# Loading expert weights in chained 512 KB quarters in a fused attention and mixture-of-experts kernel

## The chip, the cores and the metric

The kernel runs on one core of a Trainium2 chip. The metric is the device time of one execution in microseconds, the median of several runs; lower is better.

## What is computed

Sparse attention (each query keeps its 32 highest scores) over 4 x 8 heads of 576 tokens, followed by a mixture of 8 experts, of which each of the 2304 tokens takes two. The change touches the experts only:

```python
def _moe_ref(x, w_gate, w_noise, noise, w1, w2):
    logits = x @ w_gate
    noise_scale = np.log1p(np.exp(x @ w_noise))
    noisy_logits = logits + noise_scale * noise
    top2 = np.argpartition(-noisy_logits, 2, axis=1)[:, :2]
    ...
    for e in range(E):                       # 8 experts
        for k in range(2):
            mask = top2[:, k] == e
            ...
            h = np.maximum(x[mask] @ w1[e], 0.0)          # w1[e]: 512 x 1024, f32
            out[mask] += top2_w[mask, k, None] * (h @ w2[e])   # w2[e]: 1024 x 512, f32
```

## The kernel before

Attention comes first, up to about 665 us: 16 pairs of heads in 144 blocks of 128 query rows, with the scores on TensorE, the selection of the highest 32 on VectorE, and exponentials and copies on ScalarE. Its result x is written to HBM. A routing stage then sorts the tokens by expert into tiles of 128 slots. There are 43 tiles (`MAXT`), in the order of the experts; an expert fills five of them here, and what is left at the end is padding.

**The expert phase** runs once per tile n, on all engines at once:

- GpSimd (POOL) issues three row transfers of 256 KB each, by row numbers from a table: the gather of x rows into `xin` (line 515), the gather of what `out` already holds for these tokens into `prev` (line 526), and the scatter of the finished rows `y_sb` into `out` (line 535). They stand in one instruction stream: `gather(n+3)`, `scatter(n)`, `gather_prev(n+1)`. The scatter waits for VectorE's `y_sb(n)`. `gather_prev(n+1)` waits until the scatter of tile n has landed, as the same token may be in both tiles. `gather(n+4)` stands behind it and waits for TensorE's transposes of tile n+2 or n+3 as well.
- TensorE (PE) runs `turn_h(n)` (transposes of the hidden rows into `ps_s`, line 1210), `hidden_of(n+1)` (x times w1 into `ps_h`, line 1199, 24 matmuls), `turn_x(n+2)` (transposes of `xin` into `ps_x`, line 1182) and `results_of(n)` (hidden times w2 into `ps_o`, line 1225, 24 matmuls). Each f32 product is made of three matmuls on parts: high x high, low x high, high x low.
- ScalarE (ACT) makes the high parts (`hh` line 727, `xh` line 702) and `hidden` with the ReLU (line 708). VectorE (DVE) makes the low parts (`hl` line 986, `xl` line 965) and y_sb = ps_o * weight + prev (line 1001).

**The weights.** `raw1` and `raw2` hold one expert's w1 and w2 in f32, 2 MB each. In the first tile of an expert ScalarE rounds the next expert's raw weights into the high parts in `W` (`hi_weights`, line 697, four pieces), and VectorE subtracts these to get the low parts (`lo_weights`, line 932). I call this stage an opening. `W` has two sets, used in turn. `lo_ready[0]` tells that raw1 is free, `lo_ready[1]` that raw2 is. SyncE (SP), which has nothing else to issue in this phase, loads the next expert in a register loop (lines 398 to 403): it waits for `lo_ready[0]`, issues raw1 as one DMA, waits for `lo_ready[1]`, issues raw2 as one DMA. Both add 16 to `w_in`, and ScalarE waits for 32 per expert before it converts. So the raw weights for expert e+1 are loaded from the opening in which those of e were converted, and converted in the opening after. The loads of the second expert begin ahead of the first tile, and the first opening waits for them.

The first expert's weights are loaded early in the attention phase, at 36 us (lines 370 and 371), behind 18 stores of zeros and ahead of the q and k loads of the third pair, in SP's one stream.

Of the kernel before, what the change touches and what calls it, by code (L numbers as in the profile page):

```python
# [5 lines left out]
P = 128  # L6
# [19 lines left out]
def sparse_attention_moe_kernel(  # L26
# [9 lines left out]
    out: bass.AP,  # L36
):
    PAIRS, _, S = q_t.shape
    HD = v.shape[2]
    N, D = out.shape  # L40
    E = w_gate.shape[1]
# [18 lines left out]
    DC = D // P  # L60
    FC = F // P
# [40 lines left out]
    with ExitStack() as ctx, ExitStack() as phase:  # L102
        scope = ctx
        def sb(name, shape, dt=F32):
            return scope.enter_context(nc.sbuf_tensor(name, shape, dt))
# [4 lines left out]
        def sem(name):  # L110
            return ctx.enter_context(nc.semaphore(name))
# [7 lines left out]
        raw1 = sb("raw1", [P, DC, F])  # L119
        raw2 = sb("raw2", [P, FC, D])  # L120
# [151 lines left out]
        w_in = sem("w_in")  # L272
# [21 lines left out]
        def bodies(eng, body):  # L294

            for i in range(ITERS):
                body(i, i == 0, i == ITERS - 1)
# [16 lines left out]
        def weight_rows(kind, at, cols):  # L314
            return W[:, bass.ds(at, 1), kind, cols].rearrange("p a n -> p (a n)")

        def store_x(eng, pair, h):
            u = pair % 2
            row = (pair // PAIRS_B) * S
            col = (pair % PAIRS_B) * P + h * HD  # L320
            full = x_dram[row + h * HD:row + h * HD + MID * P, col:col + HD].rearrange("(c p) d -> p c d", p=P)
            half = x_dram[row + (1 - h) * MID * P:row + (1 - h) * MID * P + HD, col:col + HD]
            eng.dma_start(full, o_fin[:, u, h * (MID + 1):h * (MID + 1) + MID, :]).then_inc(x_out[u], 16)
            eng.dma_start(half, o_fin[h * HD:(h + 1) * HD, u, MID, :]).then_inc(x_out[u], 16)

        def load_raw(eng, tile, source, pair, h):
            for half in range(2):
                eng.dma_start(tile[half * HD:(half + 1) * HD, :],
                              source[bass.ds(pair, 1), h * HD:(h + 1) * HD, :].rearrange("a p s -> (a p) s"))\
                    .then_inc(first_in if pair == h == half == 0 else qk_in[h], 16)  # L330

        @block.sync
        def _(sp):
            def load_qk(pair, h):
                load_raw(sp, q_raw[h], q_t, pair, h)
                load_raw(sp, k_raw[h], k_t, pair, h)

            def load_v(pair, u):
                for h in range(2):
                    head = v[bass.ds(2 * pair + h, 1), :, :]  # L340
                    sp.dma_start(vA[u][:, h, 0:KB, 0:HD],
                                 head[:, 0:KB * P, :].rearrange("a (c p) d -> p (a c) d", p=P)).then_inc(v_in[u], 16)
                    sp.dma_start(vA[u][0:KREST, h, KB, 0:HD],
                                 head[:, KB * P:S, :].rearrange("a p d -> (a p) d")).then_inc(v_in[u], 16)


            for u in range(2):
                sp.sem_inc(x_out[u], 1)

            sp.sem_inc(qk_in[0], 32)  # L350
            for h in range(2):
                load_raw(sp, q_raw[h], q_t, 0, h)
            sp.wait_ge(ones_ready, 10)
            for u in range(2):
                load_v(u, u)
            for h in range(2):

                sp.wait_ge(qk_lo, 2 * h + 2)
                if h == 0:

                    sp.wait_ge(scores_done, DIRECT)
                load_qk(1, h)
            sp.wait_ge(zeros_ready, 1)
            sp.dma_start(x_dram[N:N + 1, :], zeros[0:1, :]).then_inc(zero_out, 16)
            for t in range(T):
                sp.dma_start(out[t * P:(t + 1) * P, :], zeros[:, :]).then_inc(zero_out, 16)
            sp.dma_start(wr[:, :, 0:E], w_gate.rearrange("(c p) e -> p c e", p=P)).then_inc(router_in, 16)
            sp.dma_start(wr[:, :, E:2 * E], w_noise.rearrange("(c p) e -> p c e", p=P)).then_inc(router_in, 16)
            sp.dma_start(noise_sb[:, :, :], noise.rearrange("(t p) e -> p t e", p=P)).then_inc(router_in, 16)
            sp.dma_start(raw1[:, :, :], w1[0].rearrange("(c p) f -> p c f", p=P)).then_inc(w_in, 16)  # L370
            sp.dma_start(raw2[:, :, :], w2[0].rearrange("(c p) n -> p c n", p=P)).then_inc(w_in, 16)

            def body(i, first, last):
                for u in range(2):
                    pair = 2 * i + u
                    if not last:
                        for h in range(2):

                            sp.wait_ge(qk_lo, 4 * (pair + 1) + 2 * h + 2)
                            load_qk(pair + 2, h)  # L380

                        sp.wait_ge(o_done, QT * (pair + 1))
                        load_v(pair + 2, u)

                    if last and u == 1:
                        for h in range(2):

                            sp.wait_ge(last_norm, 3 * h + 1)
                            store_x(sp, pair, h)
                    else:  # L390
                        sp.wait_ge(norm_done, pair + 1)
                        for h in range(2):
                            store_x(sp, pair, h)

            bodies(sp, body)

            sp.wait_ge(x_turned, 1)
            with sp.Fori(1, E) as e:

                sp.wait_ge(lo_ready[0], e)  # L400
                sp.dma_start(raw1[:, :, :], w1[bass.ds(e, 1), :, :].rearrange("a (c p) f -> p (a c) f", p=P)).then_inc(w_in, 16)
                sp.wait_ge(lo_ready[1], e)
                sp.dma_start(raw2[:, :, :], w2[bass.ds(e, 1), :, :].rearrange("a (c p) n -> p (a c) n", p=P)).then_inc(w_in, 16)


        @block.gpsimd
# [168 lines left out]
        def _(act):  # L575
# [117 lines left out]
            def hi_weights(e, at, w, half):  # L693
                raw = (raw1, raw2)[w][:, :, :].rearrange("p c n -> p (c n)")

                act.wait_ge(w_in, 32 * e + 32)
                nc.scalar.activation(weight_rows(2 * w, at, HALVES[half]), raw[:, HALVES[half]], ACT.Copy).then_inc(hi_ready, 1)

            def hi_x(n):
# [10 lines left out]
            for w in range(2):  # L710
                for half in range(2):
                    hi_weights(0, 0, w, half)
# [10 lines left out]
            def step(n, u):  # L723
                for b in range(2):

                    act.wait_ge(h_turned, 2 * n + b + 1)
                    nc.scalar.activation(hh[:, b * FH:(b + 1) * FH, :], ps_t[:, b, :].rearrange("p (c n) -> p c n", c=FH),  # L727
                                         ACT.Copy).then_inc(hh_ready, 1)
                opened = act.value_load(opens[0:1, bass.ds(n, 1)], min_val=0, max_val=1)
                with act.If(opened > 0):  # L730
                    e = act.snap(next_reg, min_val=1, max_val=E - 1)
                    if not isinstance(n, int) or n:

                        act.wait_ge(y_done, n)
                    for half in range(2):
                        hi_weights(e, e % 2, 0, half)
                if exists(n, 1):
                    relu(n + 1)
                if exists(n, 2):
                    hi_x(n + 2)  # L740
                with act.If(opened > 0):
                    e = act.snap(next_reg, min_val=1, max_val=E - 1)
                    for half in range(2):
                        hi_weights(e, e % 2, 1, half)
                    act.reg_add(next_reg, next_reg, 1)
# [531 lines left out]
```

## Time and profile before

| | us |
|---|---|
| median of 3 runs | 1259.77 |
| the runs | 1264.29, 1259.77, 1258.21 |
| the profiled execution, its own time | 1255.73 |
| its span in the profile | 1254.0 |
| TensorE busy | 1075.8 (86%) |
| VectorE, ScalarE, GpSimd busy | 860.5, 680.8, 547.4 |
| mean granted TensorE clock | 0.959 of full speed |

The page gives, over the whole span, each engine's busy time and share. All times in the rows of the trace are microseconds from the span's start, unless marked ns, and a line L697 is line 697 of the kernel. PE is TensorE, PEld its weight load, DVE VectorE, ACT ScalarE, POOL GpSimd and SP SyncE; a name with a q is the engine's instruction queue. `out<-in` names what an instruction writes and reads. For a DMA, the time to landing runs from its issue to the moment at which its semaphore tells that all data is there.

### The profile page before, as it was taken

To read this page: it belongs to the slowest core of one execution; us is meant where nothing else is said; L and a number is where in the kernel's file an instruction comes from. 1 tells how busy PE (TensorE), PEld (TensorE's weight loads), DVE (VectorE), ACT (ScalarE), POOL (GpSimd) and SP (SyncE) were. 2 spreads that over 40 slices of the span, in tenths; PEclk is the share of its full clock that TensorE was granted. 3 is DMA by queue.
4 is the path that set the end of the run, shared out by engine and by line. 5 is a ranking of instruction groups with operands and counts; after the bars stand their busy time and mean duration, and the time that the engine had idled before them with its cause. 6 is when DMAs were issued, how large, how long until landed. Compare 5 with 4: busy or idle time off the path is not lost.

```text
span 1254.0 us, 22963 instructions
## 1 busy us (share of the span) xinstructions
PE 1075.8 (86%) x6629; PEld 902.9 (72%) x6630; DVE 860.5 (69%) x2640; ACT 680.8 (54%) x1391; POOL 547.4 (44%) x608
## 2 busy tenths in 40 slices
PE   5777777888877888788884899999999999999997
PEld 3666666777666777676774678787878787888886
DVE  6999999999999999999997643333333424242121
ACT  4767778778777778787774234232323333232221
POOL 6554555554545555555530323333333434352221
PEclk9989999899899999999986899999999999999999
DMA  6702211222012210222000551515151525221110
GB/s 194 228 10 58 57 26 33 58 58 58 17 42 58 58 43 16 58 58 58 11 10 10 176 185 57 200 50 195 55 186 60 184 62 184 64 67 55 61 58 1
DMA packets 78062, 97.79 MB, mean 78 GB/s; under 512 B 47839, under 2 KB 47839, under 8 KB 77986
## 3 DMA queue, kind: packets, MB, share of 16 engines
q1 hardware_dynamic: 67346, 66.12, 17.4%
q0 software_dynamic: 10320, 30.16, 7.6%
q8 instruction: 36, 0.59, 0.2%
q10 hardware_dynamic: 320, 0.59, 0.2%
q14 instruction: 40, 0.33, 0.1%
HBM read 79.80 MB, written 20.71 MB: 80 GB/s over the span
## 4 chain that ended last, share of the span: by engine, by line
DVE 47%; PE 29%; DMA 12%; issue 7%; POOL 2%; ACT 2%; DVEq 0%; POOLq 0%; ACTq 0%; SPq 0%
DVE work L776 14%; PE ps_o L1225 14%; DVE top L790 12%; PE ps_h L1199 10%; DMA out<-y_sb,out_rows 6%; DVE fold L785 5%; DVE low L782 4%; DVE low L794 4%; DMA prev<-out,out_rows 4%; DVE fold L754 3%; DVE top L760 2%; DMA xin<-x_dram,tile_rows 2%; PE ps_s L1210 2%; DVE pick L803 2%; PE ps_x L1182 1%
## 5 line engine op out<-in xcount | busy, mean ns | idle before, releaser
L1133 PE MATMUL ps_o<-vA,pT 128*128 128x128 f32 (+3 forms) x1600 | 222.9, 297 | 121.7 <-ACT pT L641 118.9
L1133 PEld LDWEIGHTS ps_o<-vA,pT 128*128 128x128 f32 (+3 forms) x1600 | 194.7, 191 | 151.5 <-ACT pT L641 151.4
L1225 PE MATMUL ps_o<-W,hh 128*128 x688 | 224.0, 397 | 4.9 <-DVE hl L986 4.9
L1199 PE MATMUL ps_h<-W,xh 128*128 (+1 forms) x688 | 224.9, 398 | 2.3 <-DVE xl L965 2.3
L454 POOL TENSOR_TENSOR fold<-scores 128x288 int32<-128x288 int32 x144 | 120.1, 834 | 238.7 <-ACT scores L594 238.7
L1001 DVE SCALAR_TENSOR_TENSOR y_sb<-ps_o,slot_weight,prev 128x512 f32<-128x512 f32 x43 | 32.3, 751 | 227.3 <-DMA prev<-out,out_rows 115.4
L790 DVE MAX8 top<-work 128x8 f32<-128x288 f32 x432 | 174.2, 444 | 0.0
L727 ACT ACTIVATE hh<-ps_s 128x512 fp32r<-128x512 f32 x86 | 46.8, 596 | 203.9 <-PE ps_s L1210 200.0
L608 ACT ACTIVATE drop<-scores,kth 128x576 bf16<-128x576 f32 x142 | 109.4, 771 | 84.2 <-DVE kth L809 83.9
L1107 PE MATMUL ps_p<-ident,expd 128*128 128x128 f32 (+1 forms) x720 | 149.9, 294 | 3.3 <-ACT drop L608 3.3
L1225 PEld LDWEIGHTS ps_o<-W,hh 128*128 128x128 f32 x688 | 129.2, 188 | 32.6 <-issue 6.3
L1199 PEld LDWEIGHTS ps_h<-W,xh 128*128 128x128 f32 x688 | 130.2, 189 | 29.2 <-DVE xl L965 1.8
L461 POOL TENSOR_TENSOR fold<-fold 128x288 int32<-128x288 int32 x144 | 125.3, 890 | 55.7 <-DVE fold L754 55.7
L1109 PE MATMUL ps_p<-pull,drop 128*128 128x128 bf16 (+1 forms) x710 | 148.0, 234 | 0.0
L535 POOL DMA_INDIRECT out<-y_sb,out_rows x43 | 52.2, 1213 | 216.7 <-DVE y_sb L1001 207.9
L708 ACT ACTIVATE hidden<-ps_h 128x512 f32<-128x512 f32 x86 | 51.2, 596 | 156.6 <-PE ps_h L1199 156.6
L1199 PE MATMUL ps_h<-W,xl 128*128 (+1 forms) x344 | 135.2, 393 | 0.0
L1225 PE MATMUL ps_o<-W,hl 128*128 x344 | 134.2, 390 | 0.0
L1044 PE MATMUL ps_s<-split 128*128 128x288 f32 x624 | 124.1, 327 | 6.5 <-POOL split L446 6.5
L776 DVE MATCH_REPLACE8 work<-top,work 128x288 f32<-128x288 f32 x288 | 125.0, 441 | 0.0
L1107 PEld LDWEIGHTS ps_p<-ident,expd 128*128 128x128 f32 (+1 forms) x720 | 104.6, 146 | 16.6 <-ACT expd L602 3.6
L602 ACT ACTIVATE expd<-scores,neg_max 128x576 f32<-128x576 f32 x144 | 111.8, 776 | 4.7
(159 smaller groups left out, 1881.3 us busy)
## 6 DMA issues: line engine op xcount, KB each, us to landing
raw<-w SPq DMA_DIRECT2D x16, 2048.0 KB, 9.6
q_raw<-q_t SPq DMA_DIRECT2D x64, 144.0 KB, 2.9
k_raw<-k_t SPq DMA_DIRECT2D x60, 144.0 KB, 2.9
out<-zeros SPq DMA_DIRECT2D x18, 256.0 KB
vA<-v SPq DMA_DIRECT2D x32, 128.0 KB, 2.6
x_dram<-o_fin SPq DMA_DIRECT2D x32, 128.0 KB, 2.1
prev<-out,out_rows POOLq DMA_INDIRECT x43, 3.4
out<-y_sb,out_rows POOLq DMA_INDIRECT x43, 2.8
```

Of the source, the lines that this page charges most:

```text
L454: nc.gpsimd.tensor_tensor(fold[:, s % FRING, 1, :].bitcast(I32), scores[:, s % RING, 0:HALF].bitcast(I32), scores[:, s % RING, HALF:S].bit ...
L461: nc.gpsimd.tensor_tensor(fold[:, s % FRING, 1, :].bitcast(I32), fold[:, s % FRING, 1, :].bitcast(I32), fold[:, s % FRING, 0, :].bitcast(I ...
L602: nc.scalar.activation(expd[:, s % PRING, :], scores[:, s % RING, :], ACT.Exp, bias=neg_max[:, s % RING, :], scale=SCALE).then_inc(exp_rea ...
L608: nc.scalar.activation(drop[:, s % PRING, :], scores[:, s % RING, :], ACT.Relu, bias=kth[:, s % BODY, :], scale=-1.0).then_inc(drop_ready, 1)
L776: nc.vector.match_replace(work[:, a, :], top[:, s, 8 * n:8 * n + 8], work[:, a, :] if n else fold[:, s % FRING, 0, :], LOWEST).then_inc(ch ...
L790: nc.vector.max(top[:, s, 8 * n + 8:8 * n + 16], work[:, a, :]).then_inc(chain[a], 1)
L1044: mm = nc.tensor.matmul(ps[:, b, 0:HALF], qS[u][h][:, s0:s0 + P], k[:, keys], start=(n == 0), stop=(n == len(parts) - 1))
L1107: mm = nc.tensor.matmul(to, expd[:, s % PRING, keys], ident[:, :], is_transpose=True, start=True, stop=whole)
L1109: mm = nc.tensor.matmul(to, drop[:, s % PRING, keys], pull[:, :], start=False, stop=True)
L1133: mm = nc.tensor.matmul(ps_o[a:z, 0:P], pT[0:rows, s % 2, c * P + a:c * P + z], vA[u][0:rows, h, c, :], start=(c == 0), stop=(c == KB))
L1199: mm = nc.tensor.matmul(ps_h[:, b, :], x[:, c, :], w, start=(c == 0 and k == 0), stop=(c == DC - 1 and k == 2))
L1225: mm = nc.tensor.matmul(ps_y[:, :], x[:, f, :], w, start=(f == 0 and k == 0), stop=(f == FC - 1 and k == 2))
```

## The change

Each weight matrix is loaded by four DMAs of 512 KB instead of one of 2 MB: `raw1` by its four blocks of 128 rows of w1, `raw2` by four pairs of such blocks of w2. `w_in` rises by 128 per expert instead of 32, and ScalarE waits for that. For the first and the second expert the four are issued one after the other, without waits between. From the third expert on (e > 1), each quarter is issued only when its predecessor has landed; this holds for raw2's first quarter too, behind raw1's last. The register loop becomes straight code, one copy per expert.

```diff
--- before.py
+++ after.py
@@ -367,8 +367,11 @@
             sp.dma_start(wr[:, :, 0:E], w_gate.rearrange("(c p) e -> p c e", p=P)).then_inc(router_in, 16)
             sp.dma_start(wr[:, :, E:2 * E], w_noise.rearrange("(c p) e -> p c e", p=P)).then_inc(router_in, 16)
             sp.dma_start(noise_sb[:, :, :], noise.rearrange("(t p) e -> p t e", p=P)).then_inc(router_in, 16)
-            sp.dma_start(raw1[:, :, :], w1[0].rearrange("(c p) f -> p c f", p=P)).then_inc(w_in, 16)
-            sp.dma_start(raw2[:, :, :], w2[0].rearrange("(c p) n -> p c n", p=P)).then_inc(w_in, 16)
+            for c in range(DC):
+                sp.dma_start(raw1[:, c, :], w1[0, c * P:(c + 1) * P, :]).then_inc(w_in, 16)
+            for c in range(DC):
+                part = slice(c * FC // DC, (c + 1) * FC // DC)
+                sp.dma_start(raw2[:, part, :], w2[0, part.start * P:part.stop * P, :].rearrange("(c p) n -> p c n", p=P)).then_inc(w_in, 16)
 
             def body(i, first, last):
                 for u in range(2):
@@ -395,12 +398,22 @@
             bodies(sp, body)
 
             sp.wait_ge(x_turned, 1)
-            with sp.Fori(1, E) as e:
+            for e in range(1, E):
 
                 sp.wait_ge(lo_ready[0], e)
-                sp.dma_start(raw1[:, :, :], w1[bass.ds(e, 1), :, :].rearrange("a (c p) f -> p (a c) f", p=P)).then_inc(w_in, 16)
+                for c in range(DC):
+                    if c and e > 1:
+
+                        sp.wait_ge(w_in, 2 * DC * 16 * e + 16 * c)
+                    sp.dma_start(raw1[:, c, :], w1[e, c * P:(c + 1) * P, :]).then_inc(w_in, 16)
                 sp.wait_ge(lo_ready[1], e)
-                sp.dma_start(raw2[:, :, :], w2[bass.ds(e, 1), :, :].rearrange("a (c p) n -> p (a c) n", p=P)).then_inc(w_in, 16)
+                for c in range(DC):
+                    if e > 1:
+
+                        sp.wait_ge(w_in, 2 * DC * 16 * e + 16 * (DC + c))
+                    part = slice(c * FC // DC, (c + 1) * FC // DC)
+                    sp.dma_start(raw2[:, part, :], w2[e, part.start * P:part.stop * P, :].rearrange("(c p) n -> p c n", p=P))\
+                        .then_inc(w_in, 16)
 
 
         @block.gpsimd
@@ -693,7 +706,7 @@
             def hi_weights(e, at, w, half):
                 raw = (raw1, raw2)[w][:, :, :].rearrange("p c n -> p (c n)")
 
-                act.wait_ge(w_in, 32 * e + 32)
+                act.wait_ge(w_in, 2 * DC * 16 * e + 2 * DC * 16)
                 nc.scalar.activation(weight_rows(2 * w, at, HALVES[half]), raw[:, HALVES[half]], ACT.Copy).then_inc(hi_ready, 1)
 
             def hi_x(n):
```

## Rows read from the trace of the kernel before

**Rows 1.** Windows: us; busy (instructions) of PE, PEld, DVE, ACT, POOL; clock; DMA share; GB/s.

```profile
1029.00:1093.00 64.00, 61.99 (x302) 51.22 (x301) 22.26 (x24) 21.18 (x29) 23.78 (x25) 1.00 0.37 121
1093.00:1157.00 64.00, 64.00 (x317) 53.33 (x316) 24.37 (x27) 22.17 (x31) 24.31 (x26) 1.00 0.19 58
```

**Rows 2.** Waits of TensorE, 740 to 1093: us in total, times, longest us.

```profile
PE ps_x L1182 <- DMA xin<-x_dram,tile_rows: 8.0, 6, 1.5
PE ps_o L1225 <- DVE hl L986: 3.7, 5, 1.1
```

**Rows 3.** Chain that ended last, 700 to 1254: start, us, what.

```profile
750.15 5.49 PE ps_h L1199 x24
...
1069.60 5.49 PE ps_h L1199 x24
...
1131.03 5.49 PE ps_h L1199 x24
```

**Rows 4.** Chain through one opening, 770 to 810, then TensorE's timeline there.

```profile
780.58 8.96 DMA prev<-out,out_rows
...
789.65 0.76 DVE y_sb L1001
...
791.26 9.24 DMA out<-y_sb,out_rows
...
802.94 3.89 DMA xin<-x_dram,tile_rows
...
793.51 0.49 PE L1225 MATMUL ps_o<-W,hh 128*128 x1 [0.59 <-DVE hl L986]
...
806.87 0.66 PE L1182 MATMUL ps_x<-ident,xin 128*128 128x128 f32 x4 [1.28 <-DMA xin<-x_dram,tile_rows]
```

**Rows 5.** The last opening: POOL and DVE timelines; landing of prev's gathers, of y_sb's scatters.

```profile
1100.04 2.82 POOL L526 DMA_INDIRECT prev<-out,out_rows  x1 [0.27 <-POOL out_rows L524]
...
1105.86 0.75 DVE L1001 SCALAR_TENSOR_TENSOR y_sb<-ps_o,slot_weight,prev 128x512 f32<-128x512 f32 x1 [0.68 <-PE ps_o L1225]
...
DMA to landing us min/median/max: 3.4/3.5/5.2
...
DMA to landing us min/median/max: 2.6/2.8/4.0
```

**Rows 6.** Load of raw1: issue, landing (this one, the fastest); packets, MB, share.

```profile
782.63 0.37 SPq L401 DMA_DIRECT2D raw<-w  x1
...
DMA to landing us min/median/max: 9.0/9.0/9.0
...
DMA to landing us min/median/max: 7.9/7.9/7.9
...
q1 hardware_dynamic: 100, 0.41, 101.4%
...
q0 software_dynamic: 29, 0.12, 28.8%
```

**Rows 7.** Chain, 695 to 745, and TensorE's timeline in the first opening.

```profile
705.59 10.00 DMA raw<-w
...
726.88 10.36 DMA out<-y_sb,out_rows
...
743.08 0.66 PE L1182 MATMUL ps_x<-ident,xin 128*128 128x128 f32 x4 [1.54 <-DMA xin<-x_dram,tile_rows]
```

**Rows 8.** Timelines: an issue of SP in straight code; ScalarE's next conversion.

```profile
63.59 0.59 SPq L341 DMA_DIRECT2D vA<-v  x1
...
839.48 3.72 ACT L697 ACTIVATE W<-raw 128x2048 f32 x2 [0.34 <-issue]
```

**Rows 9.** Timelines at the start: SP's issues, ScalarE's reading of q.

```profile
36.63 1.56 SPq L370 DMA_DIRECT2D raw<-w  x1
...
41.35 1.57 SPq L328 DMA_DIRECT2D q_raw<-q_t  x2
...
69.19 0.68 ACT L614 ACTIVATE split<-q_raw 128x576 fp32r<-128x576 f32 x1
```

## The prediction

> **What bounds the kernel now.** The change acts on the expert phase, from about 696 us to the end, so I first ask what TensorE loses there. The windows of two stretches of equal length say it at once [rows 1]: in 64 us that hold one pair of weight loads TensorE is busy 61.99 us, in the next 64 us, which hold an opening but no load any more, 64.00 us; the granted clock is 1.00 in both. An opening is the first tile of an expert, in which ScalarE and VectorE convert the next expert's weights; there are seven, and the last has nothing left to load. So it is the loads that cost time, not the conversion. TensorE's waits between 740 and 1093 us are two lines only: six waits of 8.0 us in all for a gather of x, five waits of 3.7 us in all for `hl` on VectorE [rows 2]. The chain gives the price with the matmuls' restarts in it: from the hidden product at 750.15 to the one at 1069.60, five openings of five tiles each, are 319.45 us; the same five tiles without a load take 1131.03 - 1069.60 = 61.43 us [rows 3]. 319.45 - 5 x 61.43 = **12.3 us**, 2.46 per opening.
>
> Why a weight load stops TensorE is read from the chain through one opening [rows 4]. POOL's three row transfers run one behind the other: gather of `prev`, (y_sb on VectorE), scatter of `out`, gather of `xin`. Beside the 2 MB loads they take 8.96, 9.24 and 3.89 us. In the opening without loads the same ones, slowed only by VectorE's weight work, take at most 5.2 (prev) and 4.0 us (scatter), and an undisturbed gather 3.5 [rows 5]. The extra is d = 3.7 + 5.2 + 0.4 = 9.3 us. Now the chain without any of it: prev is issued at 780.58, y_sb can start 1105.86 - 1100.04 = 5.82 us later (it then waits for TensorE, not for prev) [rows 5], at 786.4; scatter 1.61 later; 4.0 to land; 802.94 - 800.50 = 2.45 to xin's issue; 3.5 to land: 798.0. TensorE wants xin at 806.87 - 1.28 - 0.59 = 805.0, its two waits taken off. So there is 7.0 us of slack, plus 0.6 that prev may be late before y_sb notices: **the stall is what the three delays exceed 7.6 us by**. With 9.3 that is 1.7, against 1.28 + 0.59 = 1.87 in the rows. The 0.59 has the same root: y_sb, late by 3.3 us, pushes a 2.3 us weight subtraction before `hl`.
>
> How a load delays them: the load issued at 782.63 [rows 6] has the 16 DMA engines to itself (0.41 MB in one us, 101%), and the first packets of POOL's queue appear only at 787 to 788, with 29% of them [rows 6], though prev was issued at 780.58 and, with 2.82 us for its issue as in rows 5, stood in the queue at 783.4. They wait while a large load is in front.
>
> **The change, part by part.** (1) Third to eighth expert, chained quarters. Once a predecessor has landed, 0.52 MB are in flight instead of 2.10. At 0.41 MB per us [rows 6] a chunk holds the engines 1.3 us, then they are free until the next one is issued and starts. A POOL transfer that meets one loses about 1.3 us; bounds are 0 (it falls in a pause) and the 5.2 measured beside a whole load. I take 1.3, because a chunk that has been moved cannot be waited for. Three of them: 3.9, under 7.6. So both waits of an opening go, and with them the 12.3 us of five openings. What is late next is y_sb by about 0.7 us, which the slack covers: `hl` then comes free 2.6 us sooner than now, and needs only 0.6.
>
> The first opening is a sixth: its scatter at 726.88 takes 10.36 us beside the third expert's load, and TensorE waits 1.54 us at 743.08 [rows 7]. With 4.0 + 1.3 us the scatter lands 5 us sooner, so that goes too: 1.5, plus 0.2 for the restart = **1.7 us**.
>
> What the chain itself costs: each quarter waits on SP for the landing of the one before. Bounds for one are 2.6 us (the fastest transfer of 256 KB, a scatter) [rows 5] and 9.0 (a whole load) [rows 6]; I take 7.9 - 1.57/0.41 = 4.1 us, the least disturbed whole load less the data it no longer carries, since the issue path is the same. Eight are 33 us, some 35 with POOL's transfers between them, where now there are two whole loads of 9 to 10 us. Behind the waiting instruction on SP stand only the next quarters: in this phase SP issues nothing else. Who waits for the end is ScalarE: raw is wanted at 839.48 for a chain begun at 782.63, so 56.9 us are there [rows 6, 8], 7.1 per quarter. Every load has such a tile run before it, as each expert has five tiles. Cost nothing, with over 20 us of cover; without it each us would be one of ScalarE and then of TensorE. The waits on w_in count quarters that can't overtake one another, so a chained wait is exact.
>
> The trace says the loads in quarters stay hidden. The Trainium skill (DMA: Bandwidth & Descriptors, section on measured bandwidth) speaks against the edit: batch to at least 1 MiB to get 75% of peak, and by its GpSimd fit of 2.0 us plus bytes over 436 GB/s a quarter would take an estimated 3.2 us, 26 per expert. By that too the loads end before ScalarE asks.
>
> (2) Second expert, quarters at once. Here the load is on the critical path: w2's, issued at 705.59, lands 10.00 us later, and only then does ScalarE convert, which it does before relu(1) and xh(2) [rows 7]. The same bytes pass; SP issues four instructions for one. Slow bound: the last is issued 3 x 0.59 = 1.8 us later (an issue of SP's unrolled code [rows 8]) and all of it shows: +1.8. Fast bound: smaller transfers may start moving data sooner; the fastest whole load took 7.9 [rows 6], so 2.1 sooner, all of which might show: -2.1. Between them, with data behind data either way, I take **0**.
>
> (3) First expert, eight issues for two at 36 to 38 us. Six more, at 0.59 [rows 8] to 1.56 us [rows 9], are 3.5 to 9.4 us of SP. The q load behind them, at 41.35, moves to 51 at the latest; ScalarE reads it at 69.19 [rows 9], and a whole weight load in front of it adds the 9 to 10 us seen above. Nothing. (4) The register loop becomes straight code and each wait its constant: fewer instructions on SP, hidden by the same cover. ScalarE's changed constant costs nothing.
>
> **Sum.** 12.3 + 1.7 + 0 = 14.0 us off. The profiled execution took 1255.7 us (span 1254.0), 4.0 under the median of the three runs; the stalls are absolute, so I subtract from the median: 1259.8 - 14.0 = **1245.8 us**.
>
> **Rivals.** (A) *The wait of a POOL transfer does not shrink with the load.* It could belong to any meeting with SP's queue, not to the bytes in front. The Trainium skill (same page, Queues, rings and completion order) says that an engine round-robins between queue rows packet by packet; by that the size of a load would not matter. What it would do here: chunks are in flight for 33 us and not 20, so all three transfers meet one. At a mean delay of 2.5 us the slack of 7.6 is used up; at 3.1 the stall is today's (9.3); at 4.5, the mean of prev's and scatter's now, they make 13.5, a stall of 5.9 against 1.7 per opening, 4.2 x 6 = 25 us slower, 1285. It decides at 3.1 us. Against it: no POOL packet for the first 3 us of the load while the engines ran at 101%, and shared engines only after [rows 6]; packet turns from the start would have shown otherwise. 6%.
>
> (B) *Part of it.* Mean delays of 2.5 to 3.1 us, because a transfer meets two chunks or the second late step piles on: half the stall stays, 7 us off, 1252.8. For it: scatter holds d = 5.2, the larger part, and is slow itself under VectorE's weight work (4.0 against 2.8 in the median [rows 5]). Against: the pauses. 10%.
>
> (C) *The loads are late.* If a quarter took 8 us, the chain would be 64 us against 56.9: 7 us of ScalarE, and so of TensorE, six times, 42 - 14 = 28 slower, 1288. It decides at 7.1 us per quarter, over my 4.1 by far. 2%.
>
> (D) *Nothing changes*: the stall has a second cause right behind (x_turned releases POOL's next gather, VectorE's subtraction stands before hl). The last opening, with all of these and no wait of TensorE in 64 us [rows 1], speaks against it. 4%: 1259.8.
>
> **How the numbers follow.** My forecast, all six stalls gone, gets 78%. Its own range is -2.1 to +1.8 around 1245.8, widened by some 2 for medians of few runs (the three shown span 6): 1240 to 1250. To hold 8 in 10 with the middle of (B): **1240 to 1253**. A measurement of this kernel tells about 0.5% (6.3 us) from no change. Faster by more: 78 and most of (B), 0.86. Same: the rest of (B), (D) and a little of (A), 0.07. Slower: most of (A), (C), 0.07.
>
> **What would show it.** Right: in the changed profile scatter and prev in openings land in at most 5.5 to 6.5 us, TensorE's waits for xin and hl between 740 and 1093 us are gone or under 1 us, five openings take about 307 us, raw's transfers land in some 4 us, and raw is ready 15 us or more before ScalarE asks. The second expert's w2 still lands about 10 us after its first issue. Wrong: row transfers still at 8 to 9 us (A), ScalarE waiting for raw after 760 us (C), or the step from 696 to 724 us longer by more than 2 us.

## The result and the profile after

| | before | changed |
|---|---|---|
| median of 11 runs, us | 1265.74 | 1251.11 |
| lowest and highest, us | 1258.07, 1276.81 | 1241.31, 1259.08 |
| ratio, 95% interval | | 0.9904 [0.9876, 0.9932] |
| profiled execution: its time, its span | 1255.73, 1254.0 | 1249.64, 1247.9 |
| start of the experts (first transposes of x) | 695.00 | 701.44 |
| from there to the end of the span | 559.0 | 546.5 |

The change is 0.96% faster, by its interval 8.6 to 15.6 us of the 1259.8 from which I had subtracted 14.0. The two profiles differ by only 6.1 us in span, and the last two lines say why: the expert phase became 12.5 us shorter, and the attention phase, which the change hardly touches, was 6.4 us longer in this execution; the experiments show why.

The windows of two stretches of 64 us in the changed kernel; the first holds a pair of weight loads, the second an opening without loads and the start of the padding (columns as in [rows 1]):

```profile
1035.00:1099.00 64.00, 64.00 (x313) 53.23 (x312) 24.70 (x25) 22.88 (x30) 26.08 (x27) 1.00 0.38 126
1099.00:1163.00 64.00, 64.00 (x317) 53.30 (x316) 17.55 (x25) 14.96 (x27) 19.74 (x28) 1.00 0.20 64
```

TensorE is busy all the time beside a load now, where [rows 1] had 61.99. The chain that ended last (start, us, what) shows 25 tiles, five openings among them:

```profile
756.12 5.49 PE ps_h L1212 x24
...
1063.45 5.49 PE ps_h L1212 x24
```

307.33 us, against 319.45 in [rows 3] and 307.15 for five times the stretch without a load. The waits of TensorE, 690 to 1093 us (us in total, times, longest), show that both lines of [rows 2] are gone; what is left belongs to the start of the phase:

```profile
PE ps_x L1195 <- DMA xin<-x_dram,table: 4.3, 1, 4.3
PE ps_h L1212 <- DVE xl L978: 1.4, 1, 1.4
```

One opening, by POOL's timeline and the landings of prev, of the scatter and of xin in this order, answers to [rows 4]:

```profile
786.59 2.81 POOL L539 DMA_INDIRECT prev<-out,out_rows  x1 [0.27 <-POOL out_rows L537]
...
794.08 2.24 POOL L548 DMA_INDIRECT out<-y_sb,out_rows  x1 [1.45 <-DVE y_sb L1014]
...
802.06 1.00 POOL L528 DMA_INDIRECT xin<-x_dram,tile_rows  x1 [0.27 <-POOL tile_rows L526]
...
DMA to landing us min/median/max: 5.8/5.8/5.8
...
DMA to landing us min/median/max: 5.5/5.5/5.5
...
DMA to landing us min/median/max: 5.3/5.3/5.3
```

prev lands in 5.8 us (8.96 before), the scatter in 5.5 (9.24), xin in 5.3 (3.89). Over the same transfers without a load (5.2, 4.0, 3.5, [rows 5]) that is 0.6 + 1.5 + 1.8 = 3.9 us where it was 9.3. And the loads: the page's group, SP's issues and ScalarE's next conversion.

```profile
raw<-w SPq DMA_DIRECT2D x64, 512.0 KB, 3.8
...
788.50 10.83 SPq L408 DMA_DIRECT2D raw<-w  x4
...
802.33 13.18 SPq L415 DMA_DIRECT2D raw<-w  x4
...
843.20 3.72 ACT L710 ACTIVATE W<-raw 128x2048 f32 x2 [0.34 <-issue]
```

A quarter lands 3.8 us after its issue (forecast 4.1). The chain runs from 788.50 to 802.33 + 13.18 us for the last issue plus a landing, about 819, and ScalarE asks at 843.20: 24 us of cover.

### The profile page after: what moved, and what is told of

The parts are those of the page before. It is cut to its first block, busy times and chain, and to the rows that moved or that the text cites. A ratio compares the mean times of both kernels' runs of the same rounds, so it can differ in the third digit from the quotient of the medians.

```text
span 1247.9 us, 22973 instructions
## 1 busy us (share of the span) xinstructions
PE 1080.8 (87%) x6629; PEld 909.8 (73%) x6630; DVE 868.1 (70%) x2640; ACT 681.3 (55%) x1391; POOL 547.6 (44%) x608
## 4 chain that ended last, share of the span: by engine, by line
DVE 47%; PE 45%; issue 5%; ACT 1%; POOL 1%; DMA 1%; DVEq 0%; SPq 0%; POOLq 0%; ACTq 0%
PE ps_h L1212 19%; PE ps_o L1238 19%; DVE work L789 14%; DVE top L803 12%; DVE fold L798 5%; DVE low L795 4%; DVE low L807 4%; PE ps_s L1223 3%; DVE fold L767 3%; DVE top L773 2%; DVE pick L816 2%; PE ps_x L1195 2%; DVE kth L822 1%; PE ps_o L1146 1%; PE ps_p L1247 0%
## 5 line engine op out<-in xcount | busy, mean ns | idle before, releaser
L1146 PE MATMUL ps_o<-vA,pT 128*128 128x128 f32 (+3 forms) x1600 | 227.4, 301 | 122.9 <-ACT pT L654 119.2
L1146 PEld LDWEIGHTS ps_o<-vA,pT 128*128 128x128 f32 (+3 forms) x1600 | 199.0, 195 | 152.7 <-ACT pT L654 152.6
L548 POOL DMA_INDIRECT out<-y_sb,out_rows x43 | 52.2, 1215 | 227.0 <-DVE y_sb L1014 218.3
L978 DVE TENSOR_TENSOR xl<-ps_x,xh 128x512 fp32r<-128x512 f32 x43 | 29.7, 690 | 161.6 <-ACT xh L715 161.6
```

The lines of the kernel that those rows point to most:

```text
L1146: mm = nc.tensor.matmul(ps_o[a:z, 0:P], pT[0:rows, s % 2, c * P + a:c * P + z], vA[u][0:rows, h, c, :], start=(c == 0), stop=(c == KB))
```

## The experiments

All are edits of the changed kernel unless said otherwise. "Stretch" is from the first transposes of x to the end of the span. "From tile 4" is the part of it behind the fifth turn of the hidden rows, where the clock stood at 1.00 in the profiles (but in the last tile, and in sixteenths, where it was 0.89 in the mean) and which holds five of the six openings with loads. "Slow picks" are executions of VectorE's `pick` that take about 0.8 us instead of 0.19; they are explained below.

| kernel | ratio to before, interval | start, us | stretch | from tile 4 | slow picks of 72 |
|---|---|---|---|---|---|
| before | | 695.0 | 559.0 | 492.6 | 20 |
| before_again | one run, 1259.57 us | 701.0 | 556.9 | 492.0 | 29 |
| changed | 0.9904 [0.9876, 0.9932] | 701.4 | 546.5 | 480.5 | 33 |
| no_chain | 0.9898 [0.9836, 0.9961] | 702.0 | 546.8 | 480.6 | 31 |
| halves | 0.992 [0.9886, 0.9954] | 707.9 | 547.6 | 480.6 | 38 |
| first_whole | 0.988 [0.9813, 0.9946] | 709.5 | 544.6 | 480.5 | 42 |
| no_loads | one run, 1251.76 us | 705.5 | 544.5 | 480.5 | 37 |
| halves_at_once | one run, 1247.28 us | 699.0 | 546.6 | 482.7 | 27 |
| eighths_at_once | one run, 1260.19 us | 710.4 | 548.1 | 482.1 | 42 |
| sixteenths | one run, 1375.72 us | 702.3 | 671.7 | 605.8 | 31 |
| second_whole | 0.9927 [0.9891, 0.9964] | 698.2 | 545.1 | 480.6 | 26 |
| second_chained | one run, 1268.4 us | 709.3 | 557.4 | 480.6 | 41 |
| two_sems | 0.9895 [0.9842, 0.9948] | 701.9 | 543.8 | 480.6 | 30 |
| pick_alone | 0.9724 [0.9687, 0.9761] | 683.0 | 546.7 | 480.6 | 4 |
| pick_before | 0.9854 [0.9826, 0.9883] | 688.5 | 557.9 | 492.1 | 6 |
| pick_changed | 0.9751 [0.9727, 0.9776] | 687.4 | 546.2 | 480.5 | 8 |
| pick_no_chain | 0.9745 [0.9723, 0.9767] | 688.4 | 545.9 | 480.5 | 8 |
| pick_two_sems | 0.9748 [0.973, 0.9767] | 683.0 | 546.2 | 480.6 | 2 |

### Is it the chain, or the size of the pieces?

**no_chain.** Both waits between quarters taken out.

```diff
-                    if c and e > 1:
-                        sp.wait_ge(w_in, 2 * DC * 16 * e + 16 * c)
...
-                    if e > 1:
-                        sp.wait_ge(w_in, 2 * DC * 16 * e + 16 * (DC + c))
```

> The quarters of every expert are issued at once, with no wait between them; all else as in the changed kernel. Read from the first transposes of x to the end of the span, which is 559.0 us in the kernel before and 546.5 in the changed one. Theory 1 (a row transfer waits for the bytes in front of it): 2 MB stand in front again, scatters and gathers in openings take 8 to 9 us, TensorE waits for xin about 1.3 us and for hl about 0.6 us per opening, the stretch is 558 to 560 us and the total within 0.3% of the kernel before. Theory 2 (the size of one DMA decides, as the engines turn to another queue between DMAs): the row transfers stay under 6 us and the stretch stays at 546 to 548 us, about 1% faster than before.

Theory 1, that of my prediction, falls: from tile 4 it takes 480.6 us, as with the chain. Theory 2 has the time right, but not its condition: the row transfers take 6.5 to 7.6 us, not under 6. In one opening: TensorE's last wait (as in the changed kernel), SP's four issues of a matrix, packets, MB and share of SP's queue 1 to 2 us behind the load's issue, of both queues 4 to 5 us behind it, and the landings of prev and of the scatter:

```profile
PE ps_h L1206 <- DVE xl L972: 1.4, 1, 1.4
...
789.36 1.76 SPq L405 DMA_DIRECT2D raw<-w  x4
...
q1 hardware_dynamic: 73, 0.30, 95.4%
...
q0 software_dynamic: 62, 0.20, 57.2%
...
q1 hardware_dynamic: 47, 0.15, 38.9%
...
DMA to landing us min/median/max: 7.6/7.6/7.6
...
DMA to landing us min/median/max: 6.5/6.5/6.5
```

2 MB stand in the queue after 1.76 us, yet POOL's packets take 57% of the engines' time 4 us behind the issue, and have the engines again at 7 and at 12 us. prev lands in 7.6, the scatter in 6.5: delays of 2.4 + 2.5, and 0.1 for xin, are 5.0 us in sum, under the slack of 7.6.

**halves** and **halves_at_once.** From the third expert on, two halves for each matrix, chained and at once. The edit of the second:

```diff
-                for c in range(DC):
-                    if c and e > 1:
-                        sp.wait_ge(w_in, 2 * DC * 16 * e + 16 * c)
-                    sp.dma_start(raw1[:, c, :], w1[e, c * P:(c + 1) * P, :]).then_inc(w_in, 16)
+                pieces = DC if e == 1 else 2
...
+                for c in range(pieces):
...
+                        rows = slice(c * DC // pieces, (c + 1) * DC // pieces)
+                        sp.dma_start(raw1[:, rows, :], w1[e, rows.start * P:rows.stop * P, :].rearrange("(c p) f -> p c f", p=P)).then_inc(w_in, 16)
```

> From the third expert on, 1 MB halves chained instead of 512 KB quarters. Theory 1: a half holds the engines for 1.05/0.41 = 2.6 us, three row transfers lose at most 7.7 us against a slack of 7.6, so TensorE stalls 0 to 0.5 us per opening and the stretch from the first transposes to the end is 546.5 to 549.5 us. If any meeting with a load costs the same whatever its size (the rival A), quarters would not have helped; a delay that grows faster than the size would show as 553 us or more.

> From the third expert on, two 1 MB halves per matrix, issued at once without a wait. The run with quarters at once kept the whole gain, so theory 1 in its first form (all bytes that stand in front count) fell. Theory 3: a row transfer waits only for the load that the engines are on, and gets its turn at the boundary between two loads, chained or not. A half lasts 2.6 us, so prev and the scatter lose 2.5 to 3.8 us each, 5 to 7.6 in sum against a slack of 7.6: TensorE waits under 0.3 us per opening in steady state. If 2 MB in front at once count after all, the stall of 1.9 us per opening is back.

Chained, prev, scatter and xin land in 7.4, 4.0 and 3.8 us, a sum of delays of 2.5 (2.5 to 4.0 in the five openings, where the chained quarters have 3.2 to 3.9), and nothing is lost. Theory 1 had 7.7 for this, so a chained piece of twice the size does not cost twice the delay. At once they land in 8.7, 8.0 and 3.4: a sum of 7.5 against the slack of 7.6, and from tile 4 on 2.2 us are lost in five openings, 0.4 each (0.3 had been expected at most). TensorE no longer waits for xin there, which fits the slack of 7.6 us; what it loses goes with `hl` (0.35 us at 794.69), the second late step of the prediction, which hangs on prev's delay alone. So the slack for xin ends somewhere between 7.5 us and the 9.3 of whole loads, beside which TensorE waits 1.28 us.

**eighths_at_once.** The same with eight pieces of 256 KB.

> From the third expert on, eight 256 KB pieces per matrix, issued at once. Theory 3 (a row transfer gets its turn at the next boundary between two loads): prev, issued just ahead of a load, gets its turn after at most one more piece of 0.6 us, and lands in 6 us or less, the scatter in 5 or less, where quarters at once gave 7.6 and 6.5. Rival theory 4 (the turn comes after a fixed amount that the engines have already taken on, about 1 MB): the same 7.6 and 6.5 as with quarters. TensorE's waits stay away in both, the stretch after the fifth turn of hidden is 480.5 us.

Neither theory holds as put. prev lands sooner, in 6.5 us instead of 7.6, which speaks for turns at boundaries, but the scatter takes 6.5 as with quarters, a gather of xin 9.0, and TensorE waits twice for xin, 0.9 us in all. From tile 4 on 1.6 us are lost, though the delays of the three transfers that I add up are 1.3 + 2.5 + 0.2 = 4.0 us, far under the slack: the sum leaves out the other gather of xin, issued between prev's and the scatter at 798.85, and it is the landing of that one, at 807.86, that TensorE waits for at 807.90. More and smaller pieces at once are not better than quarters. What decides when POOL's packets get the engines stays open. The Trainium skill (DMA: Bandwidth & Descriptors, Queues, rings and completion order) has an engine round-robin between queues packet by packet, several descriptors to a packet; the trace agrees in that POOL gets its share amid SP's loads (57% of the engines' time in no_chain's row above). How much later than undisturbed its transfers land, from 0.6 us (prev beside chained quarters) to 5.5 (that gather of xin), is from these runs.

**no_loads.** The loop of the loads runs for the second expert only, and ScalarE waits for a constant.

```diff
-            for e in range(1, E):
+            for e in range(1, 2):
...
-                act.wait_ge(w_in, 2 * DC * 16 * e + 2 * DC * 16)
+                act.wait_ge(w_in, 2 * DC * 16 * (1 if isinstance(e, int) and e == 0 else 2))
```

> Leaves out the weight loads from the third expert on, so these experts compute with the second one's weights. The floor of what the loads can cost: if the chained quarters are fully hidden, the stretch from the first transposes of x to the end is 546.5 us as in the changed kernel, within 0.5; if they still cost something (rival B), it is shorter by 1 to 7 us.

From tile 4 it takes 480.5 us: the quarters are hidden wholly, there is nothing left to gain in the five openings. The 2 us by which its stretch is shorter than the changed kernel's are there already at the second turn of hidden, 26.6 us behind the start against 29.1; the first load that is missing would have been issued only about then (the changed kernel issues it at 728.29, 26.9 us behind its start). They go with the clock (below).

No run loads whole matrices in straight code, so the end of the register loop is not tested by itself. halves_at_once, which is straight code too, has prev and the scatter at 8.7 and 8.0 us, near the 9.0 and 9.2 of whole loads, and loses time again; that argues for the size of the pieces, and against the loop.

**sixteenths.** Chained pieces of 128 KB, to price rival (C).

> From the third expert on, chained pieces of 128 KB, 32 per expert. Rival C priced on purpose: a piece lands 2.2 to 2.8 us after its issue, so a chain takes 32 x 2.7 = 86 us against the 57 that ScalarE leaves it. ScalarE then waits for raw at every opening from the third on, and an expert takes some 8 + 86 = 94 us instead of 61.5: 150 to 200 us slower than the changed kernel in all. If a piece took under 1.8 us, nothing would be lost.

ScalarE's waits for raw (us in total, times, longest) and the page's group for the pieces:

```profile
ACT W L719 <- DMA raw<-w: 135.3, 7, 24.2
...
raw<-w SPq DMA_DIRECT2D x192, 128.0 KB, 2.2
```

A piece lands in 2.2 us, sooner than I put it, so the loads are late by less than expected: 126 us slower in span than the changed kernel. The mechanism of (C) exists, and a queue of small pieces in a chain runs into it.

### The other parts of the change

**first_whole** and **second_whole.** The first, or the second expert is loaded as before. Of the first's edit, w1's part; w2's and the counts that are waited for go with it.

```diff
-            for c in range(DC):
-                sp.dma_start(raw1[:, c, :], w1[0, c * P:(c + 1) * P, :]).then_inc(w_in, 16)
+            sp.dma_start(raw1[:, :, :], w1[0].rearrange("(c p) f -> p c f", p=P)).then_inc(w_in, 16)
```

> The first expert's two matrices are loaded by one DMA each, as before; the rest as in the changed kernel. In the changed kernel's profile the stage ahead of the experts is 6.4 us longer than in the profile of before (first transposes of x at 701.4 against 695.0 us). If the six more issues at 36 us cause that, this kernel starts its experts at 695 +- 1 us and is 0.5% faster than the changed one, 1.5% faster than before. If it is a difference from one execution to the next, the start lies anywhere in 690 to 705 us and the ratio to before is that of the changed kernel, 0.990 within 0.003. The stretch behind it is 546.5 us in either case.

> Only the second expert's two matrices are loaded by one DMA each, as before; the others as in the changed kernel. Forecast: no difference. In the changed kernel ScalarE's first conversion begins 9.5 us after the issue of the second w2, before 10.2: if the quarters did that, it is 10.2 +- 0.2 here and TensorE's next hidden product starts up to 0.7 us later; total like the changed kernel, ratio to before 0.990 within 0.004. If quarters issued at once cost time here (+1.8 was the bound), the conversion would begin sooner than 9.5 us.

first_whole starts its experts at 709.5 us, the latest but one, so the six issues at 36 us are not what made the start later. second_whole begins its first conversion at 718.90, 10.1 us behind its issue of w2 at 708.80 (9.5 with quarters), and its stretch is 545.1 us, between those of the others. The quarters of the second expert bring 0.6 us for ScalarE at most, and nothing that shows at the end.

**second_chained.** The condition e > 1 goes, so the second expert's quarters are chained too.

> The second expert's quarters are chained like the others. Its w2 then takes four steps of about 3.9 us, the first one behind w1's last: ScalarE's first conversion begins 15 to 17 us after lo_ready instead of 9.5, and TensorE waits for relu(1): the stretch from the first transposes of x is 5 to 8 us longer than the changed kernel's 544.5 to 546.5. If the chain costs nothing even here, it is unchanged.

SP's issues of w2, ScalarE's first conversion, and TensorE's wait for it:

```profile
725.45 11.21 SPq L415 DMA_DIRECT2D raw<-w  x4
...
740.15 3.71 ACT L710 ACTIVATE W<-raw 128x2048 f32 x2 [15.01 <-DMA raw<-w]
...
PE ps_s L1223 <- ACT hidden L721: 8.7, 1, 8.7
```

The conversion begins 14.7 us behind the first issue of w2, and that issue itself came later, behind the chain of w1. TensorE waits 8.7 us for hidden, and the stretch is 10.9 us longer than the changed kernel's, 13 longer than those in which the clock rose alike (544.5); 5 to 8 had been expected. I had left out w1's part of the chain, and the clock: behind that wait TensorE's granted clock is 0.50 from 739 to 751 us, and of the 13 us, 8.7 are there at the second turn of hidden (35.1 us behind the start, 26.4 in first_whole), and 4 more at the third (52.2 against 39.5). This is what the exception for the second expert is for.

**two_sems.** w2's quarters count on a semaphore of their own.

```diff
-                act.wait_ge(w_in, 2 * DC * 16 * e + 2 * DC * 16)
+                act.wait_ge((w_in, w2_in)[w], DC * 16 * e + DC * 16)
```

> The changed kernel with a semaphore of its own for w2's quarters, so that ScalarE's conversion of w1 waits for w1 alone. In the first opening ScalarE then need not wait for the second expert's w2 ahead of relu(1) and xh(2): its wait for raw (2.2 us) and TensorE's only later wait (1.4 us for xl) go, 1 to 1.5 us less than the changed kernel in the stretch from the first transposes of x, which is 544.5 us where the clock stays at 1.00 behind its rise: 543 to 543.5. If the wait only moves behind the first w1 conversion (w2's landing before its own conversion), TensorE's wait stays over 1 us. The total can't show it (0.1%).

ScalarE's wait for raw is gone. The stretch is 543.8 us, 0.7 less than in first_whole and no_loads, whose clock behaved alike. The wait of 1.4 us for xl stayed: it is the one at 703.97, in the very first tile, which I had taken for a later one. So some half of the expected gain is there.

### Why the attention phase differed

**before_again.** The kernel before, profiled once more.

> The kernel before, profiled once more. In the profiles so far the start of the experts (first transposes of x) lies between 695.0 and 709.5 us and goes with the number of the 72 executions of VectorE's pick that take about 0.8 us instead of 0.19: 20 in the profile of before, 26 to 43 in the eight of changed kernels. If that is chance from one execution to the next, this one lies among them, with 25 to 40 slow ones and a start of 698 to 707 us; if the change causes it, it is 695 us with about 20 again. Behind the start 559 us and the twelve waits of TensorE in either case.

It starts the experts at 701.0 us, as the changed kernel did. The profile I had predicted from was the fastest execution of all of before, by 10 us under the median of the 11 runs. Its waits of TensorE, 746 to 1100 us, are those of [rows 2], a little shorter:

```profile
PE ps_x L1182 <- DMA xin<-x_dram,tile_rows: 6.0, 5, 1.4
PE ps_o L1225 <- DVE hl L986: 3.4, 5, 0.9
```

What varies is VectorE's `pick` (line 803 before), which takes 0.19 or 0.8 us. Timelines of before, where it was fast, and of first_whole, where it was slow, at the same place, and the line that groups all 72 (ns, min, median, max):

```profile
304.33 1.80 POOL L461 TENSOR_TENSOR fold<-fold 128x288 int32<-128x288 int32 x2 [1.14 <-DVE fold L754]
...
304.54 0.19 DVE L803 TENSOR_TENSOR pick<-top,low 128x34 f32<-128x34 f32 x1
...
L803 DVE TENSOR_TENSOR pick<-top,low x72: 175/193/835, 19.9 to 653.9; 128x34 f32<-128x34 f32 x72
```

```profile
302.79 1.74 POOL L471 TENSOR_TENSOR fold<-fold 128x288 int32<-128x288 int32 x2 [1.02 <-DVE fold L764]
...
303.00 0.82 DVE L813 TENSOR_TENSOR pick<-top,low 128x34 f32<-128x34 f32 x1
...
L813 DVE TENSOR_TENSOR pick<-top,low x72: 175/784/835, 20.0 to 668.4; 128x34 f32<-128x34 f32 x72
```

GpSimd's pair of subtractions (`pair_rest`) starts 0.21 us ahead of pick in both, released by VectorE's fold just ahead of the pick. So the order of the recorded starts does not tell the two cases apart; the durations do. In one VectorE gets through in 0.19 us and GpSimd's first subtraction takes 1.05; in the other that subtraction takes 0.99, and pick ends 0.05 us behind it. In all 18 profiles every slow pick ran beside an instruction of GpSimd and ended 0.05 to 0.06 us behind it, and no pick without one was slow. The Trainium skill (SBUF — State Buffer, SBUF: two separate sides) calls the port pair that the two engines share an exclusive lock: whichever starts first has it for its whole instruction. That fits the durations, pick having two inputs in SBUF; which of the two had the ports first, the recorded starts don't show. From 20 slow ones (start 695.0) to 42 (709.5) the start moves by 14.5 us, 0.66 for each, and a slow pick is 0.6 longer than a fast one.

**pick_alone**, the same kernel again as **pick_changed**, and **pick_before**. One wait more on GpSimd, on the changed kernel and on the one before.

```diff
                 pool.wait_ge(folded, g + 1)
                 pool.wait_ge(paired, g + 1)
+                if g >= 2:
+                    pool.wait_ge(pick_ready, g // 2)
```

> The changed kernel; in the attention phase GpSimd's subtraction on fold (pair_rest) also waits for VectorE's pick of the pair before, so that the two no longer start within 0.2 us of each other. If the slow picks (0.8 against 0.19 us) are picks that found GpSimd's instruction under way, none of the 72 is slow any more and the experts start 20 x 0.61 us or more sooner than 701 us, at 680 to 690, the total 1 to 2% under the changed kernel. If they have another cause, or the wait costs as much at the next step (low waits for rest_ready), the start stays at 695 to 705 us.

```profile
301.58 0.20 DVE L818 TENSOR_TENSOR pick<-top,low 128x34 f32<-128x34 f32 x1
...
301.95 1.54 POOL L476 TENSOR_TENSOR fold<-fold 128x288 int32<-128x288 int32 x2 [1.70 <-DVE pick L818]
```

The pick goes first, GpSimd 0.2 us behind it, and nothing waits for that. 4 slow picks are left (none had been expected), again beside an instruction of GpSimd; the experts start at 683.0 us, and the total is 2.8% under before. So the cause of the slow picks is shown.

> The kernel before, with GpSimd's wait for the pick. The attention phase then varies little from run to run, and the change can be priced from totals. 1232.9 us (the changed kernel with that wait) plus the 12.3 to 14.0 us of the forecast: 1245 to 1247. If the change also helped or hurt in the attention phase, the difference to pick_changed is under 10 or over 16 us.

> The changed kernel with GpSimd's wait for the pick, beside pick_before on the same chip: 1231 to 1234 us, 12 to 14 us under pick_before (1.0 to 1.1%).

> As pick_changed, but all quarters at once. If the pieces' size alone carries the gain, the same as pick_changed within 1 us; if the chain is worth something that one profile didn't show, 2 us or more slower.

> The changed kernel with GpSimd's wait for the pick and w2's semaphore of its own: 0.5 to 1.5 us under pick_changed, the fastest of all so far, 2.8% under the kernel before.

Medians of four runs on one chip: pick_before 1246.15 us (1242.26 to 1248.97), pick_changed 1233.11 (1230.2 to 1235.28), pick_no_chain 1232.57 (1228.93 to 1236.05), pick_two_sems 1231.63 (1229.96 to 1233.06). The change is worth **13.0 us** in totals that vary less than before; the two ranges lie 7.0 us apart. The chain alone is worth nothing that shows (0.5 us the other way, within the spread). The last version is 1.5 us under pick_changed by its median, which their ranges don't separate; by its ratio, 0.9748 [0.973, 0.9767], it is 2.5% faster than before (2.8% had been expected) and 1.6 points faster than the changed kernel, nearly all by the wait for the pick.

## Where the prediction was right, and where it was wrong

Two steps failed: the one on why a load delays POOL's transfers, and the base from which the sum was subtracted.

- **What the loads cost: right.** 12.3 us were forecast for five openings; from tile 4 on the three profiles with whole loads took 492.6, 492.0 and 492.1 us, those with quarters 480.5 to 480.6: 11.7 us in the mean. no_loads shows that this is all there was.
- **The first opening: right in the mean.** 1.7 us forecast. Up to the fifth turn of hidden it took 66.4, 64.9 and 65.8 us in the three profiles with whole loads, and 64.1, 64.0 and 64.5 in first_whole, no_loads and second_whole, whose clock also rose without falling back: 1.5 us in the mean, though 0.4 to 2.4 between single ones.
- **The sum: nearly.** 13.0 us by totals where the attention phase is quiet, 11.7 + 1.5 = 13.2 by the profiles, 12.1 (8.6 to 15.6) by the ratio, 14.0 forecast. The 1 us too many comes from the one profile that I priced from: its stretch of 559.0 us was the longest of the three of before (556.9, 557.9).
- **The predicted time: off, by its base (the second failed step).** 1245.8 us was the three runs' median less the sum. The median of 11 runs of before is 1265.7, 6 us above it, and the changed kernel's 1251.1 is 5.3 above my number. I had noted that the profiled execution was 4 us under the median and did not ask where the difference lay. Most likely it lay in the slow picks, as between the two profiles of before the start moves by 6.0 us with nine of them; their line stands in VectorE's groups, but the change does not touch it.
- **Why the loads delay POOL: wrong (the first failed step).** I wrote that row transfers "wait while a large load is in front" and that with the chain, "once a predecessor has landed, 0.52 MB are in flight instead of 2.10", so that a transfer loses the 1.3 us which that piece takes. The delays did sum to the 3.9 us of my forecast, but as 0.6 + 1.5 + 1.8 and not three times 1.3, and the sum is luck where its reason is concerned: with the same 2.10 MB at once in four pieces it is 5.0 us, which is enough, and with chained pieces of twice the size 2.5 to 4.0, where the same reasoning gives 7.7. The step that failed is the one from the bytes in front to the need for a chain. What the gain takes is a single load smaller than the matrix: two pieces at once still lose 2.2 of the 11.7 us, four lose none, eight lose 1.6. For quarters the chain adds 1.1 us of slack that nobody needs; for halves it brings the sum from 7.5 to 2.5. What the delay goes by in general stays open. One of my readings was wrong too: I had the engines run at 101% for the first 3 us of the load, but from 784 to 785 us SP's queue kept them only 52.8% busy, and still no packet of POOL came before 787. So full engines alone did not hold them back.
- **The slack of 7.6 us: not contradicted, but not the whole account.** With a sum of 7.5 in halves_at_once TensorE does not wait for that xin; the 2.2 us lost there go with `hl`, and eighths_at_once lost 1.6 us with a sum of 4.0, by a gather that the sum leaves out.
- **The chain's own cost: right.** 4.1 us for a quarter forecast, 3.8 measured, 24 us of cover against "over 20".
- **The second expert: right** at 0; its quarters land 0.6 to 0.7 us sooner than one load, inside my bounds of -2.1 to +1.8.
- **The first expert: right.** The eight issues took from 36 to 41.7 us, the next q load went out at 42.18 instead of 41.35, and first_whole gained nothing by undoing it.
- **The rivals.** (A) did not happen: prev's and the scatter's delays shrank. (B) and (D) did not either: from tile 4 nothing is left. (C) has its place only with smaller pieces: sixteenths was 126 us slower than the changed kernel.

## What to carry to other kernels

Cut a bulk load into pieces when small transfers of another queue stand on a critical path beside it, and try the cut alone first: here four pieces brought the whole gain without a chain, two or eight not quite, and a chain of waits is only safe where the consumer is far away. Price such a stall by adding up the delays along the chain of small transfers and comparing the sum with the slack, and look for a transfer that the sum leaves out. Before a forecast of 1% is made from one profile, look at which groups of instructions have two durations, since the profile may be a lucky execution, and the fix of that may be worth more than the change.

## What the runs showed of the hardware

- **A pick of 128x34 took 0.19 us or 0.8 beside the same instruction of GpSimd**, which took 1.05 us or 0.99; 20 to 42 of 72 were slow from one execution to the next, 14.5 us in all. A wait of GpSimd that puts it behind removed nearly all of them and made either kernel 1.5 to 1.8% faster (0.9854 for the one before; 0.9751 and 0.9724 against 0.9904 for the changed one).
- **The clock at the start of the experts differs between executions of the same code.** TensorE comes from a wait of 4.3 us for x after the routing stage and starts at a granted 0.50, the 1.2 GHz level. In the changed kernel's profile it rises at about 710, and falls back for 3 to 4 us, though TensorE was busy (start and end, us, busy, clock, DMA share, GB/s):

```profile
709.44:711.44 2.00, 2.00 (x10) 0.97 0.67 272
715.44:717.44 2.00, 2.00 (x16) 0.73 1.05 355
717.44:719.44 2.00, 2.00 (x9) 0.50 0.98 368
719.44:721.44 2.00, 2.00 (x10) 0.91 0.28 106
```

In no_loads, which has the same code up to there, the corresponding stretches are:

```profile
719.53:721.53 2.00, 2.00 (x17) 1.00 0.91 339
721.53:723.53 2.00, 2.00 (x11) 1.00 1.01 386
```

The stretches with such a dip (changed, no_chain, halves, pick_changed among them) are about 2 us longer than those without (3 in halves, where it lasted 6 us). Nine of the eighteen profiles had it and nine had not, none of the three with whole loads throughout; as kernels with the same code up to there are on both sides, the code does not decide it alone, and what does stays open.
- **Landing by size**, medians from SP's issue: 128 KB 2.2 us (sixteenths), 512 KB 3.8 (changed), 2 MB 9.6 (before). Four quarters of a matrix issued at once have a median of 5.8 (no_chain).
